# Gate logits with the gate's weights held, four chunks of the width in four column groups

**Profile.** The page is one execution under the profiler, slowest core; times in us unless marked ns, Lnnn a source line. Parts: engine busy times, 40 slices in busy tenths (PEclk is TensorE's granted clock), DMA queues, the critical chain, the costliest instruction groups (busy, mean ns, idle before and its releaser), DMA issues.

```text
span 1608.4 us, 22241 instructions
## 1 busy us (share of the span) xinstructions
PE 1585.1 (99%) x9064; PEld 1434.2 (89%) x9064; DVE 902.6 (56%) x1347; ACT 680.5 (42%) x1056; POOL 655.9 (41%) x534
## 2 busy tenths in 40 slices
PE   8799999999999999999999999999999999999999
PEld 7688999899899999989989899898999989999897
DVE  6756554654555564865555555556555555554553
ACT  5635343543443453434344443444434434343341
POOL 5524335343334452333433434544343333433331
PEclk9999999999999998999999999999999999999999
DMA  9532212121212121122212213122321221212221
GB/s 173 108 84 66 86 59 66 53 92 53 66 53 92 53 66 53 53 76 69 66 58 87 66 53 92 55 64 71 113 66 54 91 66 53 92 54 65 68 77 40
DMA packets 150229, 115.54 MB, mean 72 GB/s; under 512 B 22632, under 2 KB 120936, under 8 KB 150128
## 3 DMA queue, kind: packets, MB, share of 16 engines
q1 hardware_dynamic: 150128, 114.13, 24.5%
HBM read 110.96 MB, written 3.15 MB: 71 GB/s over the span
## 4 chain that ended last, share of the span: by engine, by line
PE 95%; DVE 3%; ACT 1%; issue 1%; POOL 0%; DVEq 0%; POOLq 0%; ACTq 0%
PE banks L598 30%; PE banks L600 30%; PE banks L599 30%; PE banks L685 1%; PE banks L535 1%; PE banks L523 1%; PE banks L551 1%; DVE k_bd L991 0%; DVE banks L1054 0%; DVE s_lo L1029 0%; PE banks L677 0%; PE banks L691 0%; ACT s_hi L827 0%; PE banks L579 0%; PE banks L594 0%
## 5 line engine op out<-in xcount | busy, mean ns | idle before, releaser
L479 POOL TENSOR_TENSOR w_lo<-w_raw,w_hi 128x1024 fp32r<-128x1024 f32 x96 | 311.9, 3249 | 723.4 <-ACT w_hi L832 723.4
L598 PE MATMUL banks<-t_lo,s_hi 128*128 128x384 f32 x1344 | 455.9, 339 | 1.9 <-DVE h_lo L1058 1.1
L600 PE MATMUL banks<-t_hi,s_lo 128*128 128x384 f32 x1344 | 452.2, 336 | 0.0
L599 PE MATMUL banks<-t_hi,s_hi 128*128 128x384 f32 x1344 | 451.8, 336 | 0.0
L598 PE MATMUL banks<-w_lo,h_hi 128*128 128x512 f32 x1152 | 449.7, 390 | 0.0
L599 PE MATMUL banks<-w_hi,h_hi 128*128 128x512 f32 x1152 | 448.8, 390 | 0.0
L600 PE MATMUL banks<-w_hi,h_lo 128*128 128x512 f32 x1152 | 448.5, 389 | 0.0
L861 ACT ACTIVATE part<-banks 128x384 f32<-128x384 f32 x384 | 188.9, 492 | 597.2 <-PE banks L600 597.0
L1054 DVE TENSOR_TENSOR banks<-banks,part 128x384 f32<-128x384 f32 x384 | 206.9, 561 | 303.8 <-ACT part L861 172.2
L865 ACT ACTIVATE h_hi<-banks 128x384 fp32r<-128x384 f32 x384 | 186.4, 492 | 256.9 <-DVE banks L1054 256.9
L1076 DVE SCALAR_TENSOR_TENSOR rows<-banks,gate,rows 128x512 f32<-128x512 f32 x258 | 189.0, 748 | 172.4 <-PE banks L600 172.4
(11 more groups left out here) (102 smaller groups left out, 658.2 us busy)
## 6 DMA issues: line engine op xcount, KB each, us to landing
w_raw<-in_moe_w SPq DMA_DIRECT2D x192, 256.0 KB, 3.1
w_raw<-in_moe_w SPq DMA_DIRECT2D x48, 1024.0 KB, 5.4
q_in<-in_q SPq DMA_DIRECT2D x8, 384.0 KB, 5.5
k_in<-in_k SPq DMA_DIRECT2D x8, 384.0 KB
out_x<-rows SPq DMA_DIRECT2D x12, 256.0 KB, 2.8
v_bd<-in_v SPq DMA_DIRECT2D x16, 184.0 KB, 6.8
v_bd<-in_mem_v SPq DMA_DIRECT2D x16, 48.0 KB
v_bd<-in_v SPq DMA_DIRECT2D x32, 4.0 KB, 6.1
```

Source lines behind the costliest of these rows:

```text
L479: pool.tensor_tensor(out=w2_lo[at][:, fs, :], in0=w2_raw[:, fs, :], in1=w2_hi[at][:, fs, :].bitcast(F32), op=ALU.subtract).then_inc(w2_lo_ ...
L598: pe.matmul(out_, lhs_hi, rhs_lo, start=start, stop=False, skip_group_check=chained)
L599: pe.matmul(out_, lhs_hi, rhs_hi, start=False, stop=False, skip_group_check=chained)
L600: return pe.matmul(out_, lhs_lo, rhs_hi, start=False, stop=stop, skip_group_check=chained)
```

**Timings so far.**

| | before |
|---|---|
| time, median of 3 (lowest to highest) | 1611.72 us (1610.08 to 1613.07) |
| profiled execution, its time / its span | 1610.58 us / 1608.4 us |
| granted TensorE clock, mean | 0.995 |
| TensorE busy | 1585.1 us (99% of the span) |
| VectorE / ScalarE / GpSimd busy | 902.6 / 680.5 / 655.9 us |
| chain that ended last | TensorE 95%, VectorE 3%, ScalarE 1%, issue 1% |

**Task.**

```python
def _moe2_ref(x, w_gate, w1, w2):
    logits = x @ w_gate                  # (1536, 512) @ (512, 8)
    logits = logits - logits.max()
    P = np.exp(logits)
    for _ in range(8):
        P /= P.sum(1, keepdims=True) + 1e-09
        P /= P.sum(0, keepdims=True) + 1e-09
        P *= N / E
    out = np.zeros((N, D), dtype=np.float32)
    for e in range(E):
        h = np.maximum(x @ w1[e], 0.0)
        out += P[:, e:e + 1] * (h @ w2[e])
    return out
```

**Modification.** The gate's weights become the weights of TensorE: each 128-row chunk of the width is held as 128x32 (8 experts and 24 columns of zeros), and 384 tokens are streamed past it. The four chunks go to four groups of 32 columns, so their products land in four groups of 32 PSUM partitions, not summed. ScalarE copies them to `t_one`, TensorE turns three blocks of 128 tokens back, and VectorE sums the four chunks while it takes them from PSUM. Each batch is done in two halves, each half in two pieces of TensorE's queue, two products apart. `wg` is set to zero by GpSimd at the start, ahead of its load.

```diff
--- before.py
+++ after.py
@@ -120,7 +120,8 @@
         ones = sb("ones", [P, P])
         gate = sb("gate", [P, TILES, E])
         small = sb("small", [P, 64])
-        wg = sb("wg", [P, DC, EB])
+
+        wg = sb("wg", [P, DC, CHUNK])
         sink = sb("sink", [P, TILES, EB])
         cols = sb("cols", [P, 2 * EB])
 
@@ -212,21 +213,30 @@
         h_hi_ready, h_lo_ready = sem("h_hi_ready"), sem("h_lo_ready")
         y_summed, y_taken = sem("y_summed"), sem("y_taken")
         x2_turned, x2_copied = sem("x2_turned"), sem("x2_copied")
-        logits_summed, logits_taken = sem("logits_summed"), sem("logits_taken")
+        wg_zeroed = sem("wg_zeroed")
+        logits_summed, logits_copied = sem("logits_summed"), sem("logits_copied")
+        logits_turned, logits_taken = sem("logits_turned"), sem("logits_taken")
         lmax_ready, lmax_turned, gmax_ready = sem("lmax_ready"), sem("lmax_turned"), sem("gmax_ready")
         gmax_spread, nmax_ready, sink_exp = sem("gmax_spread"), sem("nmax_ready"), sem("sink_exp")
         csum_ready, ctotal_ready, ones_ready = sem("csum_ready"), sem("ctotal_ready"), sem("ones_ready")
         rescaled, stored = sem("rescaled"), sem("stored")
 
 
+
+
         LAST_A = [4 * FIRST[b + 1] for b in range(B)]
         TURNS = {}
         for t in range(ST):
             TURNS[LAST_A[0] + 2, t + 1] = ("turn", 0, t)
-        TURNS[LAST_A[0] + 3, 1] = ("logits", 0, 0)
+        for th in range(2):
+            TURNS[LAST_A[0] + 3, 1 + 4 * th] = ("logits", 0, th)
+            TURNS[LAST_A[0] + 3, 3 + 4 * th] = ("turn logits", 0, th)
         for t in range(ST):
             TURNS[LAST_A[1] + 1 + t // 3, t % 3 + 1] = ("turn", 1, t)
-        TURNS[LAST_A[1] + 2, 4] = ("logits", 1, 0)
+        TURNS[LAST_A[1] + 1, 5] = ("logits", 1, 0)
+        TURNS[LAST_A[1] + 1, 7] = ("turn logits", 1, 0)
+        TURNS[LAST_A[1] + 2, 4] = ("logits", 1, 1)
+        TURNS[LAST_A[1] + 2, 6] = ("turn logits", 1, 1)
 
 
         SINK0 = LAST_A[1] + 3
@@ -340,7 +350,8 @@
             load_qk(4)
             load_v(4)
             sp.dma_start(gate[:, :, 0:EA], domain_probs.rearrange("(t p) e -> p t e", p=P)).then_inc(small_loaded, 16)
-            sp.dma_start(wg[:], w_gate.rearrange("(c p) e -> p c e", p=P)).then_inc(small_loaded, 16)
+            sp.wait_ge(wg_zeroed, 1)
+            sp.dma_start(wg[:, :, 0:EB], w_gate.rearrange("(c p) e -> p c e", p=P)).then_inc(small_loaded, 16)
             load_w1(1)
             load_qk(5)
             load_w2(0)
@@ -414,7 +425,7 @@
                     pool.wait_ge(x_taken, UNITS)
                 else:
                     pool.wait_ge(x2_copied, ST * (p % B + 1))
-                    pool.wait_ge(logits_summed, p % B + 1)
+                    pool.wait_ge(logits_turned, 2 * (p % B + 1))
 
             def sum_t1(p):
                 b = p % B
@@ -454,6 +465,8 @@
             ones_of(1)
             ones_of(2)
             ones_of(3)
+            pool.memset(wg[:], 0.0).then_inc(wg_zeroed, 1)
+            pool.wait_ge(wg_zeroed, 1)
             share_v(0)
             share_v(1)
             sum_s(0)
@@ -671,20 +684,39 @@
                 pe.wait_ge(y_taken, (HALVES * FIRST[b + 1] - 1) * ST + t + 1)
                 if b * ST + t:
                     pe.wait_ge(x2_copied, b * ST + t)
-                if b and t == 0:
-                    pe.wait_ge(logits_taken, b)
+                if b and t % 3 == 0:
+                    pe.wait_ge(logits_taken, 2 * b + t // 3)
                 for c in range(DC):
                     mm = pe.transpose(x_ps[:, c * P:(c + 1) * P], rows[b][:, t, c * P:(c + 1) * P], ident[:])
                 mm.then_inc(x2_turned, 1)
 
-            def logits(b):
-                pe.wait_ge(x2_copied, (b + 1) * ST)
+            def logits(b, th):
+
+                pe.wait_ge(x2_copied, b * ST + 3 * th + 3)
                 pe.wait_ge(small_loaded, 32)
-                for t in range(ST):
-                    for c in range(DC):
-                        mm = pe.matmul(x_ps[:, t * EB:(t + 1) * EB], rows[b][:, t, c * P:(c + 1) * P], wg[:, c, :],
-                                       start=c == 0, stop=c == DC - 1)
+                if b + th:
+                    pe.wait_ge(logits_taken, 2 * b + th)
+                for c in range(DC):
+                    mm = pe.matmul(x_ps[c * CHUNK:(c + 1) * CHUNK, 0:TH].rearrange("p (t x) -> p t x", x=P), wg[:, c, :],
+                                   rows[b][:, 3 * th:3 * th + 3, c * P:(c + 1) * P], start=True, stop=True,
+                                   tile_position=(0, c * CHUNK))
                 mm.then_inc(logits_summed, 1)
+
+            def turn_logits(b, th):
+                pe.wait_ge(logits_copied, 2 * b + th + 1)
+                for t in range(3):
+                    mm = pe.transpose(x_ps[:, t * P:(t + 1) * P], t_one[:, th, t * P:(t + 1) * P], ident[:])
+                mm.then_inc(logits_turned, 1)
+
+            def first_result(quad, i):
+
+                what, b, t = TURNS.get((quad, i), ("", 0, 0))
+                if what == "turn":
+                    turn_rows(b, t)
+                elif what == "logits":
+                    logits(b, t)
+                elif what == "turn logits":
+                    turn_logits(b, t)
 
             def keep_busy(n):
                 for _ in range(n):
@@ -740,16 +772,12 @@
             for quad in range(LATER, ALLQ):
                 m = quad // 2 - 1
                 for i in range(PRODUCTS):
-                    if (quad, i) in TURNS:
-                        what, b, t = TURNS[quad, i]
-                        if what == "turn":
-                            turn_rows(b, t)
-                        else:
-                            logits(b)
+                    first_result(quad, i)
                     if (quad, i) in COLUMN_SUMS:
                         column_sums(COLUMN_SUMS[quad, i])
                     product(quad, i)
                 for j in range(TILES_BEHIND):
+                    first_result(quad, PRODUCTS + j)
                     if quad == SINK0 - 1 and j == 0:
                         turn_largest()
                     if quad == SINK0 - 1 and j == 1:
@@ -865,10 +893,13 @@
                 act.activation(hidden_at(h_hi, quad, k), c_ps[BLOCKS[k][0]], ACT.Relu).then_inc(h_hi_ready, 1)
 
             def take_turned(quad, i):
-                if TURNS.get((quad, i), ("",))[0] == "turn":
-                    _, b, t = TURNS[quad, i]
+                what, b, t = TURNS.get((quad, i), ("", 0, 0))
+                if what == "turn":
                     act.wait_ge(x2_turned, b * ST + t + 1)
                     act.activation(rows[b][:, t, :], x_ps, ACT.Copy).then_inc(x2_copied, 1)
+                elif what == "logits":
+                    act.wait_ge(logits_summed, 2 * b + t + 1)
+                    act.activation(t_one[:, t, :], x_ps[:, 0:TH], ACT.Copy).then_inc(logits_copied, 1)
 
             def next_tokens(quad, i):
 
@@ -1079,13 +1110,18 @@
             def over_experts(x, n):
                 return x.unsqueeze(2).to_broadcast([P, TILES, n])
 
-            def take_logits(b):
-                dve.wait_ge(logits_summed, b + 1)
-                got = x_ps[:, 0:ST * EB].rearrange("p (t e) -> p t e", e=EB)
-                dve.tensor_copy(sink[:, b * ST:(b + 1) * ST, :], got).then_inc(logits_taken, 1)
-                if b == B - 1:
-                    dve.wait_ge(logits_taken, B)
-                    dve.tensor_reduce(lmax, sink[:].rearrange("p t e -> p (t e)"), AX.X, ALU.max).then_inc(lmax_ready, 1)
+            def take_logits(quad, i):
+
+                what, b, th = TURNS.get((quad, i), ("", 0, 0))
+                if what == "turn logits":
+                    dve.wait_ge(logits_turned, 2 * b + th + 1)
+                    got = x_ps[:, 0:TH].rearrange("p (t c x) -> p t c x", t=3, c=DC)[:, :, :, 0:EB]
+                    dve.tensor_reduce(sink[:, b * ST + 3 * th:b * ST + 3 * th + 3, :],
+                                      got.rearrange("p t c e -> p t e c"), AX.X, ALU.add).then_inc(logits_taken, 1)
+                    if b == B - 1 and th:
+                        dve.wait_ge(logits_taken, 2 * B)
+                        dve.tensor_reduce(lmax, sink[:].rearrange("p t e -> p (t e)"), AX.X,
+                                          ALU.max).then_inc(lmax_ready, 1)
 
             def sinkhorn_rows():
                 then(dve.tensor_reduce(tok_sum, sink[:], AX.X, ALU.add))
@@ -1199,18 +1235,18 @@
                     split_t(pass_of(quad // QUADS), PRODUCTS - 1)
                     accumulate((quad - 1) // 2 - 1, TILES_BEHIND * ((quad - 1) % 2) + 2)
                 next_tokens(quad, 1)
-                for i in (1, 4):
-                    if TURNS.get((quad, i), ("",))[0] == "logits":
-                        take_logits(TURNS[quad, i][1])
+                take_logits(quad, 3)
                 gates(quad, 1)
                 next_tokens(quad, 2)
                 add(quad, 1)
                 add(quad, 2)
```

(2 more changed lines are left out.)

**After the run.** New time over old: 0.9924, so faster.

| | before | after |
|---|---|---|
| median, four runs each (lowest to highest) | 1610.97 us (1610.08 to 1613.07) | 1600.19 us (1599.29 to 1602.43) |
| profiled execution, its time / its span | 1610.58 / 1608.4 us | 1600.31 / 1598.3 us |
| granted clock, mean of the profiled execution | 0.995 | 0.997 |
| TensorE busy | 1585.1 us | 1575.9 us |

The ratio estimated from the runs is 0.9924, with a 95% interval of 0.9907 to 0.9940: the changed kernel is 0.8% faster, a gain of 12.2 us (9.7 to 15.0). It is not the quotient of the two medians of four, which lie 10.8 us apart (0.7%); both figures lie inside the interval. TensorE is still the chain: the page's part 4 gives it 95%, as before.

The account below looks back on a forecast made before the run. The prediction took TensorE to bound the kernel (95% of the chain of waits). Its sum was 1611.7 - 18.9 (old blocks and half clock) + 5.4 (four pieces) + 0.5 (wait) = 1598.7 us, range 1595.5 to 1604.0 us.

Parts of the forecast that it names:

- What could go: Two logits blocks in TensorE's queue, 6.6 + 7.3 = 13.9 us, plus about 5.0 us lost behind them at half clock: 18.9 us.
- What comes in its place: Four pieces on TensorE, each 0.9 us of logits plus 0.45 us for three turns: four times 1.35 is 5.4 us.
- the overlap of four column groups: In each logits piece, four 384-column products in four groups take 0.76 us, put at 0.9, scaled from attention's 0.25 us.
- the prediction's two sums: Whole kernel: 1598.7 us as forecast; about 1606 us if the column groups run serially with the clock kept.
- The wait for the largest logit: TensorE waits 0.5 us for the maximum, which comes two products later and behind two more VectorE operations.
- No half-clock stretch around the pieces: Around the new logits pieces the clock stays full, as they are short and stream long rows like the attention.
- ScalarE, VectorE and the memset: ScalarE's four copies and VectorE's reductions fit into two products; GpSimd's memset at the start falls where it waits for loads.
- The step that missed: Whole-kernel sum from the base before: 1611.7 - 18.9 + 5.4 + 0.5 = 1598.7 us.

**Why the prediction was right, and where its sum was off.**

**Main cause.** The kernel became 0.8% faster (ratio 0.9924, interval 0.9907 to 0.9940; 10.8 us between the medians), because two blocks of logits, each 48 matmul records with 8 columns back to back, left TensorE's queue. They cost in two ways. The larger is the clock: each block, 6.6 and 7.3 us long, brought the granted clock from 1.00 to 0.50 inside it, for 17.1 us in all, which cost 8.5 us. With the old matmuls kept and only cut into twelve pieces between products, the clock stayed at 1.00 and the kernel took 7.3 us less (ratio 0.9955, 0.9938 to 0.9971). The smaller is the work itself: twelve pieces of 0.90 us against four of 1.32 us and a wait of 0.4 us. Counted in the traces from the first turned tile, the first instruction of the second gate, to the end, the two make 7.9 + 4.9 = 12.8 us.

**What could go: right.** The prediction counted 18.9 us: the two blocks (13.9 us), and about 5.0 us lost by products behind them at half clock. The changed kernel spends 5.3 us on its pieces and 0.4 us on a wait, and takes 12.8 us less from the first turned tile to the end; 12.8 + 5.7 = 18.5 us. This is the price in one execution: in a trace of the old logits with only the wide weight tile and its zeroing added, the blocks had 13.7 us of half-clock time and not 17.1. The prediction did not part the blocks' 13.9 us into work and clock, and did not need to, as both went.

**What comes in its place: the sum right, by two small misses that cancel.** The prediction put 0.9 us for a piece of logits and 0.45 us for its turn, 1.35 us; measured 0.99 and 0.33 us, 1.32 us. The turn was priced by its busy time, 0.15 us each, and three cost 0.33 us by distance between starts. It took the overlap of four column groups from the attention's 32-column products. With all four chunks put in one group the piece took 2.70 us where it takes 0.78 us, and the kernel 1608.35 against 1600.54 us, so the overlap is worth 7.8 us, close to the 7.3 us between the prediction's two sums (1606 and 1598.7 us). The Trainium skill, page "TensorE: Matmul & The Clock Gate", section "Measured speedup vs the span model", states 2.38 times for three column tiles; here four gave 2.70 / 0.78 = 3.5 times.

**The wait for the largest logit: right.** Forecast 0.5 us, measured 0.4 us of TensorE idle ahead of the turn of the maximum.

**No half-clock stretch around the pieces: right, the reason only in part.** The windows around them show 1.00. The prediction's reason was that the pieces are short and stream long rows. Short was enough: eight of the old records with 8 columns at a time, between products, also left the clock at 1.00.

**ScalarE, VectorE and the memset: right.** The prediction let ScalarE's copies and VectorE's sums fit into two products and GpSimd's zeroing into a time of waiting. ScalarE's copy behind the first piece runs from 375.95 to 376.44 us and the turn starts at 378.03 us, 1.6 us later; neither the copy nor VectorE's sum shows in TensorE's idle time, but for the 0.4 us above. The kernel before with the wide tile and its zeroing alone gave a ratio of 0.9998 (0.9984 to 1.0013).

**The step that missed** was the last one, taking 1611.7 us as a base from which only the sum is subtracted, with the opening of the kernel put at no difference. The prediction put 1598.7 us and the kernel took 1600.19 us; the gain was to be 13.0 us and came out as 10.8 us between the medians. With four runs each the 2.2 us between them are not clear of noise: by the ratio the gain is 12.2 us (9.7 to 15.0), and a second comparison, four runs of the changed kernel against 19 of before, gave 0.9924 (0.9905 to 0.9943) of 1613.22 us, 12.3 us (9.2 to 15.3). Both intervals hold the 13.0 us. The traces show where one execution differs from the sum. From the first turned tile on the changed kernel gains 12.8 us, but it reached that tile 2.75 us late, with 10.2 us of half-clock time near 45 and 62 us, where the profiled execution of before had none. The kernel that had only the wide tile and the zeroing was 2.2 us late there as well, without being slower over ten runs, and the changed kernel with its four chunks in one column group, whose opening is the same, was only 0.3 us late. The kernel before probably has such stretches in other executions: in 15 of 19 its mean clock was below the 0.995 that its two blocks alone made in the profiled one. The base was a favourable one: 19 and 13 further runs of the kernel before had medians of 1613.22 and 1612.04 us. That half-clock time in the opening varies, also between kernels with the same opening, is shown; what decides about it in one execution, and whether the change makes it more frequent, stays open.

**What to carry to other kernels.**

A long run of matmuls with very few columns and new weights for each can cost more than its own time, as the two blocks here did: look at the granted clock inside it and behind it, and where it is at half, price the products behind it at half rate. Cut such a run into pieces between long matmuls, or turn the product around so that the small matrix is the weights and the long one is streamed; with 32 columns of weights, four chunks side by side took 0.78 us here, where the two records of one chunk take 0.68 us (twice 0.34). When two traces are compared, compare them from a common instruction ahead of the change, since an opening with waits in it can gain or lose some us from one execution to the next, as the 2.75 and 3.60 us of the two traces of the changed kernel show.

**What the runs showed of the hardware.**

- The clock fell with TensorE never idle. Inside the old blocks matmuls and weight loads were both busy 100% of the time (10 records of 8 columns in a microsecond before the fall, 5 or 6 after it), and the clock went from 2.4 to 1.2 GHz about 4 us after the first block's start and 3 us after the second's. Eight of those records at a time between products of 1.05 us left it at 2.4 GHz. The Trainium skill, page "TensorE: Matmul & The Clock Gate", section "What's actually happening", gives the lower clock as the state of an idle engine; this trace shows it on an engine busy throughout by its records, and the measurement decides: a long run of short streams, each with new weights, brought it down too.
- A record of a plain float32 matmul with 384 columns took 0.34 us in one column group, about twice the 0.175 us between the records of the products, which have the same width and operands written as fp32r, and eight records over four groups 0.78 us.
- The old block's records of 8 columns, each with 128 columns of new weights, cost 0.10 us each at full clock (0.81 us for eight) and about 0.2 us at half clock (21 or 22 of them from 621.9 to 626.17 us).
- The time at half clock varies between executions: 17.1 us in the two old blocks in one trace and 13.7 us in another, and 0, 3.4, 6.8 or 10.2 us in the opening of the six traces.
- Executions of one kernel on one chip differed by up to 0.7%, along with the mean granted clock: 1607.45 us at 0.996 and 1618.9 us at 0.989 for the kernel before. The mean clocks differ by 0.7% too.
